# Hashed attention, SoLU layer and top-1 experts in one kernel: attention sums moved from VectorE to ScalarE, and the order of work changed around the experts' slots

### Which function is being tuned?

```python
# 1. attention, 2 x 8 heads, 768 tokens, head_dim 64: a key counts if its 6 hash bits equal the query's
mask = q_bucket[:, :, :, None] == k_bucket[:, :, None, :]
scores = np.where(mask, scale * q @ k.T, -1e9)
attn = np.exp(scores - scores.max(-1))
attn = attn / (attn.sum(-1) + 1e-9)
x = (attn @ v)                                   # -> 1536 tokens x 512
# 2. SoLU layer, 512 -> 1024 -> 512
h = x @ w_in
solu = h * softmax(h)
x = (layernorm(solu) * g_ln) @ w_out
# 3. eight experts, one for each token, 512 -> 1024 -> 512
e_idx = np.argmax(x @ w_gate, axis=1)
gate_w = softmax(x @ w_gate)[chosen]
eom = sigmoid(x @ w_output_gate)
for e in range(8):
    mask = e_idx == e
    out[mask] = gate_w * eom * (np.maximum(x[mask] @ w1[e], 0) @ w2[e])
```

### What was edited?

The attention sums leave PSUM in an activation on ScalarE rather than in a tensor_scalar on VectorE, with a semaphore of their own. The first half of slot 0's up product (and the transpose of its rows) stands ahead of the last projection. The last tile's gates stand between the two relus of slot 0, the ranks of the last group behind slot 0's turn_h, and hTl of slot 0 ahead of the tables of bases. In each slot VectorE makes hTl before it scales the slot before; ScalarE loads the metadata after the weight chunks; TensorE reads registers for a slot at other places. The diff, cut:

```diff
@@ tensor
             def turn_maxima(h):
                 pe.wait_ge(s_mm, h + 1)
-                wait(pe, s_rec, 6 * (h - 1) - 5)
+                wait(pe, s_sum, h - 1)
...
             for n in range(NT):
                 b = n % 2
                 if 0 < n < NT - 1:
                     hidden(n + 1, 1 - b, 0, False)
+                if n == NT - 1:
+                    turn_first()
                 if 0 < n < NT - 1:
                     turn_x2(n - 1, 1 - b)
                 turn_ln(n, b, n == 0)
                 if n == NT - 1:
                     turn_x2(n - 1, 1 - b)
+                    pe.wait_ge(w_low, 1)
+                    up(0, 0, 0, range(2))
+                    pe.wait_ge(w_low, 2)
+                    up(0, 0, 0, range(2, KB))
...
-            project(NT - 1, 1, range(2))
-            turn_first()
-            project(NT - 1, 1, range(2, FB))
+            project(NT - 1, 1, range(FB))
...
+            def expert_of(s):
+                return (pe.value_load(exi[0:1, ds(s, 1)], min_val=0, max_val=E - 1),
+                        pe.value_load(pai[0:1, ds(s, 1)], min_val=0, max_val=1))
...
-            pe.wait_ge(w_low, 1)
-            up(0, 0, 0, range(2))
+            up(0, 1, 0, range(2))
             turn_x2(NT - 1, 1)
-            pe.wait_ge(w_low, 2)
-            up(0, 0, 0, range(2, KB))
+            up(0, 1, 0, range(2, KB))
             logits(NT - 1, 1)
-            up(0, 1, 0)
+            turn_h(0, True)
             ranks(3)
-            turn_h(0, True)
             pe.wait_ge(w_low, 3)
             down(0, 0, 0, True, range(4))
             pe.wait_ge(w_low, 4)
-            down(0, 0, 0, True, range(4, 6))
-            turn_rows(1, 1, False)
-            down(0, 0, 0, True, range(6, FB))
+            down(0, 0, 0, True, range(4, FB))
 
             when = rare_slots(pe)
             place = place_of(1, 2)
+            turn_rows(1, 1, False)
             up(1, 0, place)
...
             def one_slot(s, c, first, left):
                 if left > 0:
+                    e, place = expert_of(s + 1)
                     with when(s + 1):
-                        up(s + 1, 0, place_of(s + 1, 2))
+                        pe.wait_ge(w_ready, 4 * e + 2)
+                        up(s + 1, 0, place)
                 with when(s):
                     turn_h(s, first)
                 if left > 0:
                     with when(s + 1):
-                        up(s + 1, 1, place_of(s + 1, 2))
+                        up(s + 1, 1, place, range(2))
+                e, now = expert_of(s)
+                if left > 0:
+                    with when(s + 1):
+                        up(s + 1, 1, place, range(2, KB))
                 if left > 1:
                     with when(s + 2):
                         turn_rows(s + 2, c, False)
                 with when(s):
-                    down(s, c, place_of(s, 4), first)
+                    pe.wait_ge(w_ready, 4 * e + 4)
+                    down(s, c, now, first)
@@ vector
-            def sums_out(h):
-                dve.wait_ge(s_rb, h + 1)
-                dve.tensor_scalar(rec, PS[:, RB, 0:HALF], EPS, None, ALU.add).then_inc(s_rec, 1)
...
             for n in range(NT):
                 b = n % 2
+                if n == NT - 1:
+                    dve.wait_ge(e_xh, 1)
+                    dve.tensor_tensor(xsl, PS[:, 1, :], words(xsh), ALU.subtract).then_inc(e_xtev, 1)
...
             ranked(2)
             finds(2)
+            scales(3)
             weighs(2)
-            scales(3)
-            dve.wait_ge(e_xh, 1)
-            dve.tensor_tensor(xsl, PS[:, 1, :], words(xsh), ALU.subtract).then_inc(e_xtev, 1)
...
             weighs(3)
+            dve.wait_ge(e_evA, 1)
+            dve.wait_ge(x_sc[0], 16 * CLOSED)
+            dve.tensor_tensor(two_banks(hTl), PS[:, 2:4, :], two_banks(words(hTh)), ALU.subtract).then_inc(e_evD, 1)
...
             dve.tensor_copy(bai[:, :], off[:, :]).then_inc(r_base, 1)
-            dve.wait_ge(e_evA, 1)
-            dve.wait_ge(x_sc[0], 16 * CLOSED)
-            dve.tensor_tensor(two_banks(hTl), PS[:, 2:4, :], two_banks(words(hTh)), ALU.subtract).then_inc(e_evD, 1)
...
             def one_slot(s, c, first, left):
-                with when(s - 1):
-                    finish(s - 1, 1 - c, first or (isinstance(s, int) and s <= 2))
                 with when(s):
                     dve.wait_ge(e_evA, s + 1)
                     dve.tensor_tensor(two_banks(hTl), PS[:, 2:4, :], two_banks(words(hTh)), ALU.subtract).then_inc(e_evD, 1)
+                with when(s - 1):
+                    finish(s - 1, 1 - c, first or (isinstance(s, int) and s <= 2))
...
-            when = rare_slots(dve)
             dve.sem_inc(w_ready, 4)
             low_chunk(1, 1, 0)
             rows_turned(1, True)
             low_chunk(1, 1, 1)
             low_chunk(1, 1, 2)
             rows_turned(2, True)
+            when = rare_slots(dve)
             low_chunk(1, 1, 3)
@@ scalar
+            def sums_out(h):
+                act.wait_ge(s_rb, h + 1)
+                wait(act, s_fin, h)
+                fn(rec, PS[:, RB, 0:HALF], ACT.Copy, bias=EPS).then_inc(s_sum, 1)
...
                 weights_high(h)
+                if h > 0:
+                    sums_out(h - 1)
                 for kt in (3, 4, 5):
...
             soft(0, 0, True)
+            sums_out(HEADS - 1)
...
-                if n == 10:
-                    gates(2)
+                if n == NT - 2:
+                    act.wait_ge(e_xt, 1)
+                    fn(xsh, PS[:, 1, :], ACT.Copy).then_inc(e_xh, 1)
             roots(3)
+            gates(2)
             high_chunk(0, 0, 3)
-            act.wait_ge(e_xt, 1)
-            fn(xsh, PS[:, 1, :], ACT.Copy).then_inc(e_xh, 1)
+            act.wait_ge(e_h, 1)
+            fn(hr[:, 0:512], PS[:, 0, :], ACT.Relu).then_inc(e_relu, 1)
             got_x2(NT - 1)
+            gates(3)
+            act.wait_ge(e_h, 2)
+            fn(hr[:, 512:1024], PS[:, 1, :], ACT.Relu).then_inc(e_relu, 1)
...
-            relus(0, True)
-            gates(3)
             act.wait_ge(e_t, 1)
             fn(two_banks(hTh), PS[:, 2:4, :], ACT.Copy).then_inc(e_evA, 1)
             high_chunk(1, 1, 0)
+            high_chunk(1, 1, 1)
             act.wait_ge(r_base, 1)
...
             load_meta(1, 1, True)
-            high_chunk(1, 1, 1)
             rows_turned(1, False)
...
             def one_slot(s, c, first, left):
...
-                if left > 0:
-                    with when(s + 1):
-                        load_meta(s + 1, 1 - c, first)
                 with when(s):
                     slot_weights(s, (2, 3))
                 if left > 0:
                     with when(s + 1):
                         slot_weights(s + 1, (0, 1))
+                if left > 0:
+                    with when(s + 1):
+                        load_meta(s + 1, 1 - c, first)
```

More of the change, by code:

```diff
@@ L283, in build @@
         ld_v = [sem(f"ld_v{c}") for c in range(2)]
-        (s_hash, s_bits, s_slot, s_nm, s_mm, s_mt, s_mc, s_st, s_exp, s_acc, s_pv, s_rb, s_rec,
+        (s_hash, s_bits, s_slot, s_nm, s_mm, s_mt, s_mc, s_st, s_exp, s_acc, s_pv, s_rb, s_sum, s_rec,
          s_fin, s_ones, s_zeros) = [sem(n) for n in ("s_hash", "s_bits", "s_slot", "s_nm", "s_mm", "s_mt", "s_mc",
-                                            "s_st", "s_exp", "s_acc", "s_pv", "s_rb", "s_rec", "s_fin", "s_ones", "s_zeros")]
+                                            "s_st", "s_exp", "s_acc", "s_pv", "s_rb", "s_sum", "s_rec", "s_fin", "s_ones", "s_zeros")]
         m_xh = sem("m_xh")
@@ L657, in turn_first, with up @@
                 m.then_inc(e_xt, 1)
+            def up(s, g, place, part=range(KB)):
+                if g == 0:
+                    pe.wait_ge(e_xtev, s + 1)
+                    wait(pe, e_relu, 2 * s)
+                for k in part:
+                    x_k = slice(k * P, (k + 1) * P)
+                    high, low = [ds(place * PLACE + part + k * F + g * 512, 512) for part in (W1H, W1L)]
+                    mm(PS[:, g, :], xsh[:, x_k], W[:, high], start=(k == 0), stop=False)
+                    mm(PS[:, g, :], xsh[:, x_k], W[:, low], start=False, stop=False)
+                    m = mm(PS[:, g, :], xsl[:, x_k], W[:, high], start=False, stop=(k == KB - 1))
+                    if k == KB - 1:
+                        m.then_inc(e_h, 1)
             for n in range(NT):
@@ L693, in turn_rows @@
                 m.then_inc(e_xt, 1)
[L695 to L706, removed]
             def turn_h(s, first):
@@ L726, in down @@
                         m.then_inc(e_o, 1)
+            def expert_of(s):
+                return (pe.value_load(exi[0:1, ds(s, 1)], min_val=0, max_val=E - 1),
+                        pe.value_load(pai[0:1, ds(s, 1)], min_val=0, max_val=1))
             def place_of(s, ready):
-                e = pe.value_load(exi[0:1, ds(s, 1)], min_val=0, max_val=E - 1)
-                place = pe.value_load(pai[0:1, ds(s, 1)], min_val=0, max_val=1)
```

(19 more changed lines are left out.)

### What did one profiled run look like?

The page is one execution under the profiler, slowest core; times in us unless marked ns, Lnnn a source line. Parts: engine busy times, 40 slices in busy tenths (PEclk is TensorE's granted clock), DMA queues, the critical chain, the costliest instruction groups (busy, mean ns, idle before and its releaser), DMA issues.

```text
span 639.5 us, 9826 instructions
## 1 busy us (share of the span) xinstructions
PE 585.1 (91%) x2896; PEld 438.4 (69%) x2897; DVE 397.1 (62%) x642; ACT 279.8 (44%) x430; POOL 227.8 (36%) x164
## 2 busy tenths in 40 slices
PE   2789999999999999999999998958999999999984
PEld 0565565655656565888888887847887877877863
DVE  3757898888989847454557676665446654565420
ACT  1254554554545543333536337153445445544310
POOL 4278888798887883001002211110000010001010
PEclk9999999999999999999999999878999999999997
DMA  6788495775959530997000107336665675563100
GB/s 185 168 240 226 126 261 139 233 209 151 254 139 298 170 112 33 354 374 262 1 1 23 62 1 263 145 110 220 212 178 174 198 240 185 180 207 124 33 11 27
DMA packets 49146, 104.32 MB, mean 163 GB/s; under 512 B 7501, under 2 KB 10445, under 8 KB 49104
## 3 DMA queue, kind: packets, MB, share of 16 engines
q1 hardware_dynamic: 41536, 91.57, 46.4%
q10 hardware_dynamic: 5328, 5.91, 3.7%
q0 software_dynamic: 2240, 6.31, 2.5%
HBM read 52.15 MB, written 32.62 MB: 133 GB/s over the span
## 4 chain that ended last, share of the span: by engine, by line
PE 71%; issue 6%; ACT 6%; ACTq 5%; DVE 4%; DMA 3%; SPq 2%; DVEq 0%; POOL 0%; POOLq 0%
PE PS L539 10%; PE PS L527 5%; PE PS L507 4%; PE PS L528 4%; PE PS L612 3%; PE PS L570 3%; PE PS L702 3%; PE PS L572 3%; PE PS L571 3%; PE PS L722 3%; PE PS L613 3%; PE PS L614 3%; PE PS L704 3%; PE PS L703 3%; PE PS L723 3%
## 5 line engine op out<-in xcount | busy, mean ns | idle before, releaser
L1230 ACT ACTIVATE at_PT<-PS 128x384 f32<-128x384 f32 x192 | 84.6, 491 | 105.5 <-PE PS L528 104.9
L1482 POOL TENSOR_TENSOR at_acc<-at_acc,at_PT 128x768 f32<-128x768 f32 x64 | 108.0, 1687 | 10.7 <-ACT at_PT L1230 5.2
L803 DVE TENSOR_REDUCE sb_nm<-PS 128x1 f32<-128x768 f32 x96 | 90.2, 955 | 23.2 <-PE PS L507 18.8
L1160 DVE TENSOR_TENSOR at_W<-at_raw,at_W 128x2048 f32 (+1 forms) x28 | 63.0, 2288 | 62.0 <-ACT at_W L1310 59.1
L1541 POOL DMA_INDIRECT out<-at_yb,sb_to x16 | 15.8, 985 | 196.7 <-DVE at_yb L1172 196.7
L527 PE MATMUL PS<-at_A,at_B 102*128 102x384 f32 x192 | 75.1, 391 | 7.9 <-ACT at_PT L1230 7.9
L1310 ACT ACTIVATE at_W<-at_raw 128x2048 f32 (+1 forms) x32 | 59.9, 1908 | 48.7 <-issue 48.7
L539 PE MATMUL PS<-at_PT,at_V 128*64 128x385 f32 x384 | 68.9, 492 | 2.4 <-ACT at_PT L1230 2.4
L528 PE MATMUL PS<-at_A,at_B 128*128 128x384 f32 x192 | 67.0, 349 | 0.0
L722 PE MATMUL PS<-at_W,at_hTh 128*128 (+1 forms) x128 | 53.1, 415 | 12.8 <-DVE at_hTl L1189 7.6
L507 PE MATMUL PS<-at_B,at_A 76*128 76x384 f32 x192 | 57.6, 389 | 6.8 <-DMA at_B<-at_HB 4.8
(11 more groups left out here) (166 smaller groups left out, 1092.9 us busy)
## 6 DMA issues: line engine op xcount, KB each, us to landing
at_raw<-w SPq DMA_DIRECT2D x32, 1024.0 KB, 6.1
rows_by_expert<-at_blank SPq DMA_DIRECT2D x5, 2570.0 KB, 24.0
rows_by_expert<-at_empty SPq DMA_DIRECT2D x4, 1542.0 KB, 7.6
at_A<-at_H SPq DMA_DIRECT2D x32, 192.0 KB, 2.7
rows_by_expert<-at_empty SPq DMA_DIRECT2D x11, 514.0 KB, 4.6
at_B<-at_H SPq DMA_DIRECT2D x28, 192.0 KB, 3.6
at_stg<-w_solu SPq DMA_DIRECT2D x16, 256.0 KB, 4.2
at_XS<-rows_by_expert ACTq DMA_DIRECT2D x16, 256.0 KB, 2.6
```

Source lines behind the costliest of these rows:

```text
L803: dve.tensor_reduce(nm[:, col:col + 1], slot(h, j), AX.XY, ALU.max, negate=True).then_inc(s_nm, 1)
L1230: fn(PT[:, kt, g, 0:HALF], PS[:, STB + g, 0:HALF], ACT.Exp, scale=SCALE).then_inc(s_exp, 1)
L1482: pool.tensor_tensor(total, PT[:, 0, :, 0:HALF] if kt == 1 else total, PT[:, kt, :, 0:HALF], ALU.add).then_inc(s_acc, 1)
```

### How long did it take before?

| | before |
|---|---|
| time, median of 3 runs | 638.51 us (637.33 to 639.87) |
| profiled execution, its own time | 641.4 us |
| profiled execution, span | 639.5 us |
| TensorE matmul busy | 585.1 us, 91% |
| VectorE busy | 397.1 us, 62% |
| ScalarE busy | 279.8 us, 44% |
| GpSimd busy | 227.8 us, 36% |
| mean granted TensorE clock | 0.977 of full speed |

### What was predicted before the run?

TensorE, busy nearly the whole span, was taken as the bound; attention 1, middle 3.3 and slots 4.7 us summed to 9 us, 629.5 us. As some waits would move rather than go, it said 630.5 us, range 624 to 636.5.

### Faster or slower?

Change in run time: -0.53%.

| | before | after |
|---|---|---|
| time, median | 638.51 us (3 runs); 639.74 us with three more beside the changed kernel | 635.09 us (634.33 to 635.73, 6 runs) |
| ratio after / before | | 0.9947, 95% interval 0.9930 to 0.9963 |
| profiled execution, time / span | 641.4 / 639.5 us | 635.3 / 633.5 us |
| TensorE, VectorE, ScalarE busy | 585.1, 397.1, 279.8 us | 582.5, 388.0, 286.2 us |

The account below looks back on a forecast made before the run.

Parts of the forecast that it names:

- Slots: In the slots: without the scaling and metadata load ahead, TensorE's eight hTl waits lose about 0.6 us each, 4.7 us.
- Middle: Around the last projection and ahead of slot 1: gaps filled and register reads earlier, together 3.3 us less.
- The second part of that term: Ahead of slot 1: the 2.3 us issue wait goes nearly whole, since registers are read before the transposes.
- The ranks behind slot 0's transposes: In the middle: ranks put behind turn_h give back about half of 2 us; slot 1's rows about 1 us earlier.
- the way to the other side: Middle: gates ahead of second relu; if scatter slips 3 us and the eight waits only move, 642 us; slower 0.05.
- Attention: In the attention heads: sixteen copies leave VectorE for ScalarE, which takes them in while TensorE works; 1 us less.

### Why was the prediction right in direction and too large?

Forecast were 630.5 us, 8 us less; measured were 635.1 us, 3.4 us less by the ratio (4.7 by the medians of six runs). The direction held and the time lay in the range, but by the ratio the gain was less than half of what was forecast.

**The main cause of the gain is the new order inside a slot.** Two moves alone, VectorE's low part of the hidden tile (hTl) ahead of the scaling of the slot before, and ScalarE's weight chunks ahead of the metadata load, brought the kernel before from about 638.9 to 632.15 us (6.7 us; 7.6 by the ratio of 0.9881). The rest of the change gave back part of it: with only these two moves undone the changed kernel took 641.03 us, 1.9 us more than before by its ratio of 1.003.

**Slots: forecast 4.7 us less; measured 6.65 us less in the traces.** The place was right, the size too small and the mechanism half right. Seven of the eight waits for hTl went, 4.9 us of the recorded 7.6; the eighth, 2.6 us, belongs to the last slot and stayed. But the stretch of twelve slots became 6.65 us shorter (153.84 to 147.19), because each wait costs about 0.24 us more than its record. And the forecast charged the scaling's 0.66 us to each wait. With the scaling alone put ahead again the kernel took 634.62 us, as fast as the changed one: it fits into the time in which VectorE waits for ScalarE. With the metadata load alone put back it took 636.91 us, with both 641.03 us. The early load held up ScalarE's chunks, these held up VectorE's, and only then did the scaling stand in TensorE's way.

**Middle: forecast 3.3 us less; this term of the sum failed.** It had two parts. The first said that behind the 1.4 us wait ahead of the last projection TensorE runs at 0.43 us a matmul, and that filling the gap with half of slot 0's first product brings the last logits 2 us earlier, of which half is left at slot 1. Against the one execution from which that was read, the logits did come 2.0 us earlier, 347.8 instead of 349.8 us after head 1's sums. But how long the lower clock (1.2 of 2.4 GHz) lasts differs between executions of the old order, all with the same 1.4 us wait: with attention alone changed the logits came after 346.5 us and from 400 to 416 us the clock was 0.99 instead of 0.84; with only the two moves in the slots they came after 348.0 us at 0.89. The mean of the three is 348.1 us, so the gain is about 0.3 us. The new order had the full clock in the projection in all five traces, so the mechanism holds. Its price was put at nothing: twelve more matmuls of slot 0 stand ahead of the logits, and against the old order at full clock they come 1.3 us later. The Trainium skill's page "TensorE: Matmul & The Clock Gate", Part 1 on the clock gate, says of the start of a kernel that the number of matmuls at the lower clock differs between runs; the three windows here, in the middle of a kernel, agree, with 0.84, 0.89 and 0.99.

**The second part of that term, the register reads ahead of slot 1: forecast 2.3 us less.** That wait, put down to issue, did go. But the transposes of slot 1's rows now start 18.4 us after the last logits (16.7 before), which took back 1.7 us: the rows come later, behind the later ranks, and the reads now stand ahead of the transposes. In the changed kernel's trace both end together, the rows' load at 428.4 us and the reads at 428.6. All told slot 1's first product came 368.4 us after head 1's sums, against 369.0 us as the mean of the three executions of the old order (370.8, 367.6 and 368.8): about 0.7 us where 3.3 were forecast.

**The end: put at nothing, and 2.0 us lost.** TensorE's register reads stand outside the condition on a slot in the changed kernel, so they run for the slots that hold no rows too. Ten of them come behind the last matmul, and TensorE's queue ends the kernel 2.0 us after GpSimd, whose last drain ended it before. All five traces with this code show it, by 1.6 to 2.9 us; the three with the old code do not. No run moved the reads back alone, so this is read from the traces and the diff.

**The ranks behind slot 0's transposes: forecast to give back about half of the 2 us; they cost more.** They started 5.7 us after the last logits instead of 3.7, since the transposes waited 3.0 us for the second relu, which stood behind the last gates. With the ranks alone put ahead again the changed kernel took 632.07 us (ratio 0.9882, against 0.9947), and slot 1 started 1.3 us sooner after the logits. This is the way to the other side that the prediction named; it happened, but the waits in the slots went away and outweighed it.

**Attention: forecast 1 us less, measured nothing.** The heads took 185.8 us as before (185.9), and the attention part alone had a ratio of 0.9987 with 1 just inside its interval. TensorE's waits for the exponentials stayed (7.9 us before, 8.1 after), and relief for VectorE took none of them away.

What stays open: by the traces the slots (-6.65), the middle (-0.7) and the end (+2.0) come to about 5.3 us less, and the measured gain is 3.4 by the ratio and 4.7 by the medians; the old order's middle alone differs by 3.2 us between executions, so the runs cannot say more. The ranks' place explains 1.5 us of slot 1's start in the traces, counted from head 1's sums, and 3.0 us by the medians. The early half of slot 0's first product was not tried alone.

### What carries over to other kernels?

Look at what stands ahead of the late operand on the engine that makes it, and then at what held that engine's own work up: two small items in two queues can cost 0 and 2 us singly and 6 us together, so undo them singly and both at once. Before a gain is claimed for a stretch at the lower clock, see whether another execution of the same code has it; compare the profiled execution's own time with the median. An operation that is moved to fill a gap moves whatever stands behind it, here the ranks on which the next stage's rows hang. When register reads are moved earlier, see that they stay inside the condition of the work they serve, and look at what each queue does behind the last matmul.

### What did the runs show of the hardware?

TensorE's granted clock in the same code, behind the same 1.4 us wait, differed between executions: 0.84, 0.89 and 0.99 from 400 to 416 us, and the last logits came 349.8, 348.0 and 346.5 us after head 1's sums.

TensorE's queue spends time on register reads even where no matmul follows: behind the last matmul ten reads of 0.30 us each, with the register work and the branches around them, kept it going for 10.2 us (1.0 us without such reads, in the kernel before).

A short wait of TensorE cost about 0.24 us more than its record; why is not shown. Before, a slot without a wait takes 12.27 us (448.13 to 460.40); the next has a recorded wait of 0.21 us and takes 12.71 us, to 473.11. Over twelve slots, seven recorded waits of 4.94 us in all made the stretch 6.65 us longer than without them.

```profile
448.13 0.60 PE L692 MATMUL PS<-sb_cst,at_XS 128*128 128x128 f32 x4
460.40 0.60 PE L692 MATMUL PS<-sb_cst,at_XS 128*128 128x128 f32 x4
461.21 0.49 PE L722 MATMUL PS<-at_W,at_hTh 128*128 x1 [0.21 <-DVE at_hTl L1189]
473.11 0.60 PE L692 MATMUL PS<-sb_cst,at_XS 128*128 128x128 f32 x4
```
